# A two-level prefix scan, a reordered prologue, and the prefixes and half of the feature turns placed one level sooner

### What does this kernel compute?

```python
mag = np.sqrt(a_re * a_re + a_im * a_im)
scale = np.minimum(mag, 0.999) / (mag + 1e-06)
a_re_n, a_im_n = a_re * scale, a_im * scale
for t in range(S):
    new_re = ar * S_re - ai * S_im
    new_im = ar * S_im + ai * S_re
    S_re, S_im = new_re + einsum('bhd,bhe->bhde', k[:, :, t], v[:, :, t]), new_im
    y[:, :, t] = einsum('bhd,bhde->bhe', q[:, :, t], S_re)
x = y.transpose(0, 2, 1, 3).reshape(B * S, H * D)
h = x @ w_in
x = (maximum(h, 0) + log1p(exp(-abs(h)))) @ w_out
logits = x @ w_gate + modality_bias[modality_id]
e_idx = argmax(logits); gate_w = softmax(logits)[e_idx]
out[mask_e] = gate_w * (maximum(x[mask_e] @ w1[e], 0) @ w2[e])
```

### Which lines change?

The scan goes from six doubling steps over 64 totals to two levels: three steps inside 16 groups of 4, four doubling steps over the 16 group ends, and one product that spreads the ends over the groups. The word lists are reordered: "pre" and "apply" stand one level sooner, "q0 q1" before level six, "q2 q3 k0 k1" before level seven; ScalarE copies the crossed scores before its last softplus. The copies of `near` into `attn` (`spread`) go from ScalarE to GpSimd. In the prologue the masks are made after "n0", the clearing of `sc` goes to ScalarE (a copy of `ident`), the prefixes are turned after the decay turns, and the second unit's totals are turned inside the first slot. In the routing TensorE runs 24, 38 and 18 matmuls whose results nobody reads (`keep_warm`).

```diff
@@ -44,7 +44,9 @@
 NSC = 2
 NNORM = 7
 NPREP = 5 * 4 + 4 - 1
-NSCAN = 6 * 4 + 4 - 2
+NG = 16
+PG = NB // NG
+NSCAN = (PG - 1) * 4 + 4 * 4 + 6 + 4 - 2
 GU = PB * FG // UB
 LAG = 1
 
@@ -64,16 +66,15 @@
         eng.sem_inc(passed, 1)
 
 
-PE_PREP = "tot pre r0 r1 r2 r3 q0 q1 q2 q3 k0 k1 k2 k3 tot1"
-PE_SLOT = ("1 w0 up w1 down 2 w2 up w3 down 3 w4 up down 4 w5 up pre r0 r1 down 5 w6 up r2 r3 6 w7 down0 q0 q1 down1 q2 q3 7 "
-           "k0 k1 w8 up0 k2 k3 up1 keys0 keys1 down0 keys2 keys3 down1 cross0 cross1 state0 state1 tot out0 out1")
-ACT_PREP = ("squares root1 root2 offset tot double squares root1 root2 pre r0 r1 r2 r3 q0 q1 q2 q3 k0 k1 k2 k3 p1 offset "
-            "tot1")
-ACT_SLOT = ("w0 p2 w1 soft x1 w2 p3 w3 soft squares w4 p4 double soft x3 root1 w5 p5 pre r0 r1 soft root2 w6 r2 r3 soft b6 w7 "
-            "q0 q1 q2 q3 b7 k0 k1 spread x5 w8 k2 k3 keys0 keys1 keys2 keys3 p1 soft offset cross0 cross1 tot y0 y1")
-DVE_PREP = "n0 n1 c1 c2 c3 c4 c5 n2 n3 diag scan n0 apply featq featk n1 c1 c2 c3 c4 c5"
-DVE_SLOT = ("1 P1 m1 soft n2 2 P2 m2 soft n3 3 P3 m3 soft n0 4 P4 m4 soft apply 5 P5 m5 soft featq featk 6 m6 n1 7 m7 soft "
-            "c1 c2 c3 c4 c5 state0 state1 diag")
+PE_PREP = "tot r0 r1 r2 r3 pre q0 q1 q2 q3 k0 k1 k2 k3 tot1"
+PE_SLOT = ("1 tot1 w0 up w1 down 2 w2 up w3 down 3 w4 up pre down 4 w5 up r0 r1 down 5 w6 up0 q0 q1 up1 r2 r3 6 w7 down0 q2 q3 "
+           "down1 k0 k1 7 w8 up0 k2 k3 up1 keys0 keys1 down0 keys2 keys3 down1 cross0 cross1 state0 state1 tot out0 out1")
+ACT_PREP = "squares root1 root2 offset tot double squares r0 r1 r2 r3 pre root1 root2 q0 q1 q2 q3 k0 k1 k2 k3 p1 offset tot1"
+ACT_SLOT = ("w0 p2 tot1 w1 soft x1 w2 p3 w3 soft squares w4 p4 double soft x3 pre w5 p5 r0 r1 soft root1 w6 q0 q1 r2 r3 root2 "
+            "soft b6 w7 q2 q3 k0 k1 b7 x5 w8 k2 k3 keys0 keys1 p1 keys2 keys3 cross0 cross1 soft tot offset y0 y1")
+DVE_PREP = "n0 masks diag n1 c1 c2 c3 c4 c5 n2 n3 scan n0 apply featq featk n1 c1 c2 c3 c4 c5"
+DVE_SLOT = ("1 P1 m1 soft second n3 2 P2 m2 soft 3 P3 m3 soft apply 4 P4 m4 soft featq n0 5 P5 m5 soft featk 6 m6 n1 7 m7 "
+            "soft c1 c2 c3 c4 c5 state0 state1 diag n2")
 
 
 def bank_of(j):
...
@@ -397,19 +398,44 @@
                 till(scan_step, g * NSCAN + done[0])
 
             till(taken, prep_turn(b, u, "tot") + 1)
-            for i in range(6):
+
+            def within(at, n):
+                return view(t, at, [[2 * NB, 2], [NB, 2], [PG, n]])
+
+            def again(r, at, n):
+                return view(t, r * 2 * NB + at, [[0, 2], [NB, 2], [PG, n]])
+
+            def one_of(r, at, n):
+                return view(t, r * 2 * NB + at, [[NB, 2], [PG, n]])
+
+            def held(x, n):
+                return view(x, 0, [[2 * n, 2], [n, 2], [1, n]])
+
+            def held_of(x, r, n):
+                return view(x, r * 2 * n, [[n, 2], [1, n]])
+
+            def chain(to, by, n):
+                times(within(to, n), again(0, by, n), again(1, by, n), held(scan1, n), held(scan2, n), one_of(0, to, n),
+                      one_of(1, to, n), held_of(scan1, 0, n), held_of(scan1, 1, n), held_of(scan2, 0, n),
+                      held_of(scan2, 1, n), None)
+
+            for k in range(1, PG):
+                chain(k, k - 1, NG)
+            for i in range(4):
                 d = 1 << i
-                n = NB - d
-
-                def both(x, at):
-                    return view(x, at, [[2 * NB, 2], [NB, 2], [1, n]])
-
-                def one_of(x, r, at):
-                    return view(x, r * 2 * NB + at, [[NB, 2], [1, n]])
-
-                times(both(t, d), view(t, 0, [[0, 2], [NB, 2], [1, n]]), view(t, 2 * NB, [[0, 2], [NB, 2], [1, n]]),
-                      both(scan1, 0), both(scan2, 0), one_of(t, 0, d), one_of(t, 1, d), one_of(scan1, 0, 0),
-                      one_of(scan1, 1, 0), one_of(scan2, 0, 0), one_of(scan2, 1, 0), scanned if i == 5 else None)
+                chain(PG - 1 + PG * d, PG - 1, NG - d)
+            rest = [[NB, 2], [PG, NG - 1], [1, PG - 1]]
+            size = 2 * (NG - 1) * (PG - 1)
+            packed_rest = [[size // 2, 2], [PG - 1, NG - 1], [1, PG - 1]]
+            for r in range(2):
+                for x, by in ((scan1, 0), (scan2, 1)):
+                    step(ops.tensor_mul(view(x, r * size, packed_rest), view(t, r * 2 * NB + PG, rest),
+                                        view(t, by * 2 * NB + PG - 1, [[NB, 2], [PG, NG - 1], [0, PG - 1]])))
+            till(scan_step, g * NSCAN + done[0])
+            step(ops.tensor_sub(view(t, PG, rest), view(scan1, 0, packed_rest), view(scan2, size, packed_rest)))
+            ops.tensor_add(view(t, 2 * NB + PG, rest), view(scan2, 0, packed_rest), view(scan1, size, packed_rest)
+                           ).then_inc(scanned, 1)
+            till(scan_step, g * NSCAN + done[0])
             till(scanned, g + 1)
             if half_of(u) == 1:
                 eng.sem_inc(scan_step, 3)
...
@@ -570,12 +596,27 @@
                 wait(pool, same_ready, g, pool_passed)
                 nc.gpsimd.tensor_mul(same_prod[:, :], rows[:, 0, :, :, :].rearrange(flat),
                                      rows[:, 1, :, :, :].rearrange(flat)).then_inc(same_step, 1)
+                wait(pool, same_step, g + 1, pool_passed)
+
+            def spread(b, u):
+
+                g = b * UB + u
+                wait(pool, level_used, (g + 1) * NMASK, pool_passed)
+                for hh in range(2):
+                    wait(pool, scored[hh], g * NSC, pool_passed)
+                for blk in range(C // BLK):
+                    mine = slice(blk * BLK, (blk + 1) * BLK)
+                    nc.gpsimd.tensor_copy(
+                        attn[mine, :, :, :].rearrange("p h q (c x) -> p (h q c) x", c=NC)[:, :, blk * BLK:(blk + 1) * BLK],
+                        near[u % 2][mine, :, :, :].rearrange("p h q (c x) -> p (h q c) x", c=NC)).then_inc(spreaded, 1)
+                wait(pool, spreaded, (g + 1) * (C // BLK), pool_passed)
 
             def body(b):
                 for u in range(UB):
                     if not is_last(b, u):
                         scan(pool, nc.gpsimd, pool_passed, *following(b, u))
                         diagonal(*following(b, u))
+                    spread(b, u)
 
             diagonal(0, 0)
             slots(body, lambda: None, pool)
@@ -680,20 +721,6 @@
                 act.activation(view(mixed, 0, [[w, 2], [2 * w, nb], [1, w]]),
                                view(f, 4 * HS, [[w - 2 * HS, 2], [2 * w, nb], [1, w]]), ACT.Copy
                                ).then_inc(packed, 1)
-
-            def spread(b, u):
-
-                g = b * UB + u
-                act.wait_ge(consts, ALL_CONSTS)
-                act.wait_ge(level_used, (g + 1) * NMASK)
-                for hh in range(2):
-                    wait(act, scored[hh], g * NSC)
-                for blk in range(C // BLK):
-                    mine = slice(blk * BLK, (blk + 1) * BLK)
-                    copy = act.activation(
-                        attn[mine, :, :, :].rearrange("p h q (c x) -> p (h q c) x", c=NC)[:, :, blk * BLK:(blk + 1) * BLK],
-                        near[u % 2][mine, :, :, :].rearrange("p h q (c x) -> p (h q c) x", c=NC), ACT.Copy)
-                copy.then_inc(spreaded, 1)
 
             def blocks(b, u, j):
 
@@ -791,8 +818,9 @@
                     elif word == "double":
                         if up:
                             double_decay(*up, older_turn(*up, "r3"))
-                    elif word == "spread":
-                        spread(b, u)
+                    elif word == "tot1":
+                        if isinstance(b, int) and (b, u) == (0, 0):
+                            take_totals(0, 1, PREP_TABLE[word], PREP_TABLE[word] % 2)
                     elif word == "tot":
                         if third:
                             take_totals(*third, turns[word], parities[word] % 2)
@@ -819,14 +847,19 @@
                         assert False, word
 
             act.sem_inc(x2_ready, FREE)
+            act.wait_ge(consts, IDENT_READY)
+            for hh in range(2):
+                act.activation(sc[hh][:, :].rearrange("p (a b) -> p a b", b=P), view(ident, 0, [[0, 4], [1, P]]), ACT.Copy)
             pre = ACT_PREP.split()
             squares_of(0, 0)
             inverse_root(0, 0)
             inverse_of_root(0, 0)
             inverse_offset(0, 0)
             for i, word in enumerate(pre[4:], 4):
-                if word in ("tot", "tot1"):
-                    take_totals(0, int(word == "tot1"), PREP_TABLE[word], PREP_TABLE[word] % 2)
+                if word == "tot1":
+                    break
+                if word == "tot":
+                    take_totals(0, 0, PREP_TABLE[word], PREP_TABLE[word] % 2)
                 else:
                     stages(0, 0, [word], PREP_TABLE, PREP_TABLE, (0, 0), (0, 1))
 
...
@@ -1034,6 +1067,9 @@
                     elif word[0] == "w":
```

(50 more changed lines are left out.)

### What did one profiled run look like?

How to read it: one execution, slowest core, us unless ns; L and a number is a source line. 1 busy time by engine, 2 the same in 40 slices (tenths; PEclk the granted TensorE clock), 3 DMA queues, 4 the chain that set the end, 5 groups by cost and what they waited for, 6 DMA issues and landing times. The chain is left out here.

```text
span 1420.9 us, 29128 instructions
## 1 busy us (share of the span) xinstructions
PE 1220.1 (86%) x10365; PEld 852.1 (60%) x10366; DVE 865.2 (61%) x1497; ACT 668.3 (47%) x1233; POOL 446.9 (31%) x499
## 2 busy tenths in 40 slices
PE   0336867999899889889989999999669999999997
PEld 0226756767667667667667667777445555555554
DVE  6887888798888879888988976411332222222221
ACT  3455666676766766766767756533201111111110
POOL 2156247155155253362472460000011111111110
PEclk9866659999999999999999999999869999999999
DMA  3712121131321130122121120000368130100000
GB/s 81 231 36 51 45 46 46 22 76 27 73 50 46 35 80 18 50 67 48 47 65 33 35 46 21 2 20 12 122 225 329 33 115 30 35 27 31 19 18 2
DMA packets 124747, 85.09 MB, mean 60 GB/s; under 512 B 86056, under 2 KB 118902, under 8 KB 124240
## 3 DMA queue, kind: packets, MB, share of 16 engines
q1 hardware_dynamic: 120656, 74.00, 18.7%
q0 software_dynamic: 3968, 9.45, 2.1%
HBM read 70.63 MB, written 10.81 MB: 57 GB/s over the span
## 5 line engine op out<-in xcount | busy, mean ns | idle before, releaser
L976 PE MATMUL acc<-w_out_sb,gT 128*128 128x392 f32 x768 | 277.9, 500 | 0.0
L993 PE MATMUL ph<-xT,w_in_sb 128*128 128x256 f32 x1152 | 274.9, 387 | 0.2 <-DVE gT L1219 0.2
L1170 DVE TENSOR_TENSOR feat<-feat,decay 96x1536 f32<-96x1536 f32 x112 | 210.8, 1882 | 66.4 <-PE sc L902 58.8
L388 POOL TENSOR_TENSOR scan<-total 128x252 f32<-128x252 f32 (+2 forms) x90 | 95.1, 1057 | 445.9 <-ACT total L644 436.1
L993 PEld LDWEIGHTS ph<-xT,w_in_sb 128*128 128x128 f32 x1152 | 212.3, 191 | 32.5 <-issue 0.7
L1499 ACT ACTIVATE hid<-p 128x512 f32<-128x512 f32 x62 | 37.0, 597 | 343.1 <-PE pht L1549 248.0
L976 PEld LDWEIGHTS acc<-w_out_sb,gT 128*128 128x128 f32 x768 | 143.0, 193 | 79.0 <-issue 3.4
L1539 PE MATMUL p<-ring,xgT 128*128 x372 | 171.3, 597 | 1.9 <-DVE xgT L1671 1.0
L1560 PE MATMUL po<-ring,hidT 128*128 x496 | 165.2, 486 | 0.7 <-DVE hidT L1678 0.7
L1560 PEld LDWEIGHTS po<-ring,hidT 128*128 128x128 f32 x496 | 91.9, 190 | 58.9 <-issue 1.4
L680 ACT ACTIVATE mixed<-feat 96x768 f32<-96x768 f32 x80 | 70.3, 879 | 112.1 <-DVE feat L1170 111.6
(11 more groups left out here) (188 smaller groups left out, 1998.7 us busy)
## 6 DMA issues: line engine op xcount, KB each, us to landing
ring<-in_moe_w SPq DMA_DIRECT2D x16, 1536.0 KB, 12.3
ra<-in_a_re SPq DMA_DIRECT2D x32, 144.0 KB, 3.0
ra<-in_a_im SPq DMA_DIRECT2D x32, 144.0 KB, 3.0
rq<-in_q SPq DMA_DIRECT2D x32, 144.0 KB, 3.0
rk<-in_k SPq DMA_DIRECT2D x32, 144.0 KB, 3.0
rows<-in_q SPq DMA_DIRECT2D x64, 72.0 KB, 2.3
rows<-in_k SPq DMA_DIRECT2D x64, 72.0 KB, 2.3
vt<-in_v SPq DMA_DIRECT2D x64, 72.0 KB, 2.3
```

The lines of the kernel that those rows point to most:

```text
L388: step(ops.tensor_mul(p1, x, pre))
L976: mm = pe.matmul(acc[t][:, 0:DM + NE], gT[:, par, f2 * TP + t * P:f2 * TP + (t + 1) * P], w_out_sb[:, 2 * j + f2, :], start=(j == 0 and f2 ...
L993: mm = pe.matmul(ph[par][:, f2 * TP:(f2 + 1) * TP], w_in_sb[:, kk, (2 * j + f2) * P:(2 * j + f2 + 1) * P], xT[:, kk, p * TP:(p + 1) * TP], ...
L1170: nc.vector.tensor_mul(both, both, factor).then_inc(updated, 1)
```

### How fast was the old version?

| what | value |
|---|---|
| time, median of 3 runs | 1423.6 us (1422.31 to 1424.79) |
| the profiled execution | 1422.64 us, its span 1420.9 us |
| busy share PE, DVE, ACT, POOL | 86%, 61%, 47%, 31% |
| busy PE, 200 to 1000 us | 738.80 of 800 us, granted clock 0.97 |
| busy PE, 60 to 200 us | 82.05 of 140 us, granted clock 0.53 to 0.73 |
| busy PE, 1000 to 1060 us | 37.27 of 60 us, granted clock 0.72 |

### Faster or slower?

The edit cost 2.4% of the run time.

The changed kernel takes 1458.2 us (1452.5 to 1460.3) where the kernel before takes 1423.0 us on the same chip: 2.4% slower, ratio 1.0244 with the interval 1.0215 to 1.0274. The profiled execution's span is 1456.4 us against 1420.9.

A forecast was written before the change was run, and what follows sets the result against it. From about 200 to 1000 us TensorE was taken as the bound, busy 739 of 800 us. Copies 20, prologue 10, routing 5 and first batch 3 sum to 38 us saved: 1386 us, range 1360 to 1412.

The forecast's parts named there:

- The step that failed: TensorE's wait for the scan's last level, 100 to 1000 us: left at 24.0 us despite a shorter scan and sooner prefixes.
- The gain from the copies: TensorE's waits on ScalarE's copies: half the feature waits and most of the crossed waits go, about 20 us.
- The feature turns: TensorE's waits for the feature turns' copies, 20.7 us from 100 us on: half of them, 10 us, should go.
- The crossed scores: TensorE's waits for copies of the crossed scores, 16.5 us: most, 12 us, go as ScalarE copies them before a softplus.
- The prologue and the first batch: Masks moved into a gap and second totals off the first slot's path: 10 us; shorter slots in the first batch: 3 us.
- The routing: Routing's 48 matmuls, 10.5 us at a lowered clock: kept warm, they and the first expert matmuls give about 5 us.
- The strongest way to slower: All 34 scan operations pay 0.46 us of disturbance: scan 29 us, TensorE waits some 7 us in 12 slots, near 1445 us.

The follow-up runs named there:

- My first attempt to fill a pause: The changed kernel with 36 unread 128x128 matmuls on TensorE before its wait for the scan, in every slot from the second batch on: 1503.9 us.

### Why was the prediction wrong?

The prediction was 1386 us, 38 us faster than the kernel before; the kernel went from 1423.0 to 1458.2 us, 35 us slower.

**The cause: the prefixes are asked for sooner than the scan can deliver them.** With the prefixes' turn and their application put back one level (and two pairs of turns exchanged, so that they don't wait for the application), the changed kernel takes 1412.6 us instead of 1458.2, and its ten attention slots with dense work 552.5 us instead of 591.6: 25.0 us less idle time of TensorE and 14.1 us less busy time. With that move alone made in the kernel before, that kernel goes from 1422.7 to 1493.3 us. In one slot followed in the traces (at 477 us after the change) TensorE reaches the turn 17.0 us after the start of a scan of 21.3 us and stands 4.4 us; of the ten dense slots seven have such a wait of 4.25 to 4.55 us, two one of 2.4 to 3 us and one none. In the ten slots TensorE's wait for the scan grew from 11.0 to 36.0 us, which is nearly all of the idle time that it gained (46.4 to 72.8 us). There is other work behind the turn (four down matmuls, a level, six up matmuls), but it runs its list in order. VectorE stands too: its wait for the prefixes rises from 39.5 to 92.7 us (60 to 1040 us), and level four, behind the application in its list, waits with it.

**The step that failed** is the one that set the wait for the scan at zero change. I said that the scan would be 2 to 4 us shorter and the prefixes asked for some 6 us sooner, "so I leave the 24 us of waiting as they are". Both sizes were about right (3.6 and 7.3 us in the slot followed), but their difference is a loss of 3.7 us in such a slot, and there was no slack to absorb it: TensorE already waited for the scan 12 times from 100 us on. By the forecast's own sizes the loss is 2 to 4 us a slot. The wait came out at 53.4 us where I left it at 24.0 (100 to 1000 us); the sum had no term for those 29 us. The scan that I had read (495.4 to 515.5 us, 20.1 us long) hid this: it is the one of the ten slots that had slack, as TensorE came to its result 8.4 us after it was done. The other nine scans took 24.6 to 25.3 us, and TensorE waited for eight of them.

**The gain from the copies did not come either.** I counted 20 us for fewer waits on ScalarE's copies. With the prefixes put back, and so without the main loss, the kernel gains 10 us of the forecast 38. In the traces its ten slots take 552.5 us where the kernel before takes 550.0, with 47.7 us of idle time of TensorE against 46.4, and its gain lies before them (7.6 us) and behind them (5.8 us). The waits moved to other copies (30.9 us on those of the decay turns); why they did is not shown.

**A second term was missing:** after a pause of 4.4 us TensorE works at a lower clock (the four down matmuls behind the pause take 5.37 us for 2.80, at a granted clock of 0.52 for 1.00, which are the levels of 1.2 and 2.4 GHz; over the ten slots 0.93 for 0.97), and its busy time in the ten slots grew by 15.3 us with the same work. The Trainium skill, "TensorE: Matmul & The Clock Gate", section "HAM oscillation — how this bites in real kernels", describes a kernel in which TensorE waits before every tile, is throttled again by the wait, and starts each next tile at the lower clock. The trace agrees, with a factor of 1.92 on those four matmuls. With the pause filled by 18 matmuls that nobody reads they took 2.80 us in one such slot, yet the kernel took 1462.4 us, not less than the 1459.3 of the changed kernel beside it; so what gave time back was to be rid of the pause, and the clock's own share is not shown.

**The feature turns.** I expected half of the wait on their copies (10 us) to go; it grew from 20.7 to 35.3 us. The first k turn, now in front of level seven, stands 2.2 us in a slot, since the copy that it needs comes on ScalarE behind a softplus and the blocks of level six. With all feature turns put back where they had been the changed kernel took 1445.4 us (1440 to 1457), yet its traced slots were no shorter (591.3 us); their part, 13 us by the medians, is not settled.

**The crossed scores** were right as to their own wait: the 16.5 us are gone, but other waits took their place. That it comes of ScalarE copying them before its last softplus, and not of the copies that it handed to GpSimd, no run separates.

**The prologue and the first batch** were half right (10 and 3 us forecast): the first level starts 13.6 us sooner, and the scan of unit 1 some 8 us sooner (56.5 us for 64.4), but by the scan of unit 5 only 0.6 us of it is left: the four slots between take 220.1 us for 212.8. With the prefixes put back 7.6 us of the gain arrive there.

**The routing** was right: 5 us forecast; from the start of its 24 matmuls (x48) to the end the kernel takes 380.4 us for 386.8, 6.4 us less, and those matmuls alone 5.54 for 10.48.

**The strongest way to slower** named the right place, a wait of some 7 us a slot for the scan, and a time near 1445 us, but for the wrong reason: I let the 34 operations make the scan longer (29 us). It became shorter. I had taken about 13 us for it undisturbed; it took 16.9 us in the first slot and 19.5 to 21.8 in the others, since single operations still take 1.88 us where they take 0.36 undisturbed. In the slot followed the longest such operations (1.88, 1.77 and 1.65 us) each started while VectorE ran a product of two tiles (1.91, 1.80 and 1.86 us) and ended 0.1 to 0.3 us behind it. The first of them, from 458.84 to 460.72 us, stands beside this one:

```profile
458.58 1.91 DVE L1206 TENSOR_TENSOR feat<-feat,decay 96x1536 f32<-96x1536 f32 x1
```

The Trainium skill, "SBUF — State Buffer", section "Who interferes with whom", says that a VectorE instruction with two SBUF inputs contends with a GpSimd instruction that reads SBUF. The trace agrees, with these three operations.

### What carries over to other kernels?

Before an instruction is moved forward in an in-order engine's list, compare the time at which it would be reached with the time at which its producer is done, both from the producer's start: here 17 us against 21. Read both in every round, since one round can have slack that the others lack. Sooner is only better while the producer is done first, and a list that already shows short waits on that producer in most rounds has none. A shorter producer and an earlier consumer must be netted, and a net loss counts once for every round; what the pause does to the engine's clock may come on top. And a wait that is taken away counts as a gain only if the engine's idle time falls with it: here the wait on the crossed scores went, and others took its place.

### What did the runs show of the hardware?

An fp32 matmul of 128x128 with 128 columns stands in the trace as two records: 36 of them gave x72, 8.20 us, so 0.23 us each at the full clock, and not the 0.11 us that one record suggests. The four down matmuls stand as x8 and the routing's 24 as x48 for the same reason, while the four turns of a unit's prefixes stand as x4. My first attempt to fill a pause was twice too long because I had taken a record for a matmul. The Trainium skill, "FP8 and Floating Point Precision", section "TensorE Precision Notes", says that true fp32 takes four passes through the array, which the two records do not show; this trace can't tell passes apart.

What the clock does behind a pause of some 2 us differs from slot to slot: behind a wait of 2.21 us for a feature turn's copy the changed kernel's matmuls ran at a granted clock of 1.00, in other slots behind the same wait at about half speed. In the changed kernel the three up matmuls behind it took the 1.56 us of the full clock in four of nine slots, and in none of seven (2.4 to 2.9 us) with the pause before it filled by matmuls. This suggests that filling one pause can shift the slow stretch behind the next; with so few slots it isn't shown.
